# Attention stages of a fused attention and feed-forward kernel issued one step later

## The chip, the cores and the metric

The kernel runs on one core of one Trainium2 chip. The metric is the device time of one execution in microseconds, the median of several runs. Everything below on time comes from one profiled execution of the same program, and times in the trace count from the start of its span.

## The reference

Three stages follow one another. First chunked attention: four batches, eight heads, 768 positions, head size 64. Each chunk of 32 queries sees 8 memory keys and a window of 56 keys (16 to its left, the chunk itself, 8 to its right). Then two feed-forward networks on the 3072 tokens, model size 512, hidden size 2048, the first with a squared ReLU, the second with `h - tanh(h)`.

```python
for c in range(nc):
    k_full = np.concatenate([mem_k, k[:, :, l_start:r_end]], axis=2)
    v_full = np.concatenate([mem_v, v[:, :, l_start:r_end]], axis=2)
    scores = scale * np.matmul(q_c, k_full.transpose(0, 1, 3, 2))
    a = np.exp(scores - np.max(scores, axis=-1, keepdims=True))
    a = a / (np.sum(a, axis=-1, keepdims=True) + 1e-09)
    out[:, :, c_start:c_end] = np.matmul(a, v_full)
x = out.transpose(0, 2, 1, 3).reshape(B * S, H * D)
r = np.maximum(x @ w_in, 0.0)
x = (s * (r * r) + b) @ w_out
h = x @ w2_in
return (h - np.tanh(h)) @ w2_out
```

## The kernel before

The tokens are cut into 8 tiles of 384. All weights stay in SBUF. Every operand of a feed-forward matmul is split into a high and a low part (`w_hi`, `w_lo`, `x_hi`, `x_lo`, `g_hi`, `g_lo`), and each product is three matmuls: high by high, high by low, low by high. The program goes over the 8 tiles for the first network, and then over the 8 tiles for the second.

Each engine has its instructions in an order written out by hand, and engines wait for one another by semaphores. The order of a tile is a list of 18 steps, `STEPS = M + DOWN_LAG`, for 16 slices of the hidden size:

- At step s below 16, TensorE does `up(s)` (lines 295 to 297): 12 matmuls of 128 by 384 into `h_ps`. ScalarE applies the activation (line 443), VectorE computes the value (line 599), ScalarE rounds it to `g_hi` (line 452), VectorE subtracts to `g_lo` (line 609).
- At step s of 2 and more, TensorE does `down(s - 2)` (lines 318 to 320): 12 matmuls into `acc_ps`.

Steps 0 and 1 therefore have an up alone, and steps 16 and 17 a down alone. In tile 0, `up(0)` and `up(1)` are done in the prologue already, slice by slice, and steps 0 and 1 have neither. Tile 0 also splits the first network's weights as it goes: at step s of 1 and more ScalarE writes `w_hi` of slice s + 2 (line 407) and VectorE `w_lo` (line 547), and `up(m)` waits for `w_lo` of slice m.

Into the first seven of the first network's tiles (tiles 0 to 6) the attention for the next tile is woven. A tile has 12 units of attention (4 head pairs by 3 blocks of 128 tokens), taken in 3 quads of 4 units. Each quad goes through these stages, with the step (for quad v) at which they stand in the lists:

- scores, at 6v: TensorE, 128 small matmuls into `att_ps` (line 260). VectorE masks an edge and finds the peaks (lines 557, 560, 562); ScalarE takes the exponentials, half of them in this step and half in the next (line 416), behind the activation and the `g_hi` of the step.
- transposes of the probabilities, at 6v + 2: TensorE, 4 transposes (line 267), which wait for `probs_exp`. VectorE inverts the sums (lines 566, 568) and copies the transposed probabilities to SBUF (line 573), between the value and the `g_lo` of the step.
- contexts, at 6v + 3: TensorE, 128 small matmuls (line 280), which wait for `probsT_copied`. VectorE scales them (line 580).
- second transposes ("the turn"), at 6v + 4: TensorE, 4 transposes (line 287), which wait for `context_scaled`. ScalarE copies them to `x_raw` (line 426), behind the activation and the `g_hi` of the step.

In TensorE's list the attention stage of a step stands behind the up and ahead of the down. The scores of the next quad wait for `context_copied`, the copy to `x_raw` of the quad before. SyncE's loads of later quads (`load_quad`, line 202) wait for `context_ready`.

At the end of a tile ScalarE writes `x_hi` from `x_raw` in four slices (line 429), which waits for the copies of all three quads, and VectorE writes `x_lo` (line 586). Only then both engines drain the tile's accumulators to `y` (lines 463 and 621), which SyncE stores. The next tile's `up(0)` waits for each slice of `x_lo` ahead of the three matmuls that read it; its `down(0)` waits for the drain and for `g_lo` of slice 0. `up(m)` waits for the activation of slice m - 2, as `h_ps` has two halves.

The lists of stages are these, and TensorE, ScalarE and VectorE all go by them:

```python
S_STEPS = {6 * v: v for v in range(QUADS)}
T_STEPS = {6 * v + 2: v for v in range(QUADS)}
C_STEPS = {6 * v + 3: v for v in range(QUADS)}
X_STEPS = {6 * v + 4: v for v in range(QUADS)}
```

Attention for tile 0 itself stands in a prologue with an order of its own, which doesn't use the lists.

Of the kernel before, what the change touches and what calls it, by code (L numbers as in the profile page):

```python
# [31 lines left out]
QUADS = UNITS // QUAD  # L32
# [6 lines left out]
P_SLOTS = 2  # L39
QKV_SLOTS = 9  # L40
S_STEPS = {6 * v: v for v in range(QUADS)}
T_STEPS = {6 * v + 2: v for v in range(QUADS)}
C_STEPS = {6 * v + 3: v for v in range(QUADS)}
X_STEPS = {6 * v + 4: v for v in range(QUADS)}
W_FIRST = 3
W_LAST = [2 * M - 2, 2 * M - 1]
W_POOL = 2 * M - DOWN_LAG - 1
# [3 lines left out]
def build(nc, qkv_in, ident_in, sb_in, w1, w2, out):  # L51
# [4 lines left out]
    with ExitStack() as ctx:  # L56
# [191 lines left out]
        def _(pe):  # L248
            def quad_scores(A, v):
                loaded, count = quad_load(A, v)  # L250
                pe.wait_ge(loaded, 64 * count)
                if not first(A):
                    pe.wait_ge(context_copied, QUADS * A + v)
                sc = scores_at(A, v)
                for i in range(QUAD):
                    q, k, _ = unit_parts(A, QUAD * v + i)
                    for c in range(CHUNKS):
                        for hd in range(2):
                            rows = slice(hd * HDIM, (hd + 1) * HDIM)
                            mm = pe.matmul(sc[c * CHUNK:(c + 1) * CHUNK, hd, i], q[rows, c], k[rows, c],  # L260
                                           start=True, stop=True)
                mm.then_inc(scores_ready, 1)

            def quad_transpose(A, v):
                pe.wait_ge(probs_exp, 2 * (QUADS * A + v + 1))
                for i in range(QUAD):
                    mm = pe.transpose(turned_at(A, v)[:, i // 2, i % 2],  # L267
                                      probs[:, v % P_SLOTS, i].rearrange("p h k -> p (h k)"), ident[:])
                mm.then_inc(probsT_ready, 1)

            def quad_context(A, v):
                pe.wait_ge(probsT_copied, QUADS * A + v + 1)
                at = context_at(A, v)
                for i in range(QUAD):
                    _, _, val = unit_parts(A, QUAD * v + i)
                    for c in range(CHUNKS):
                        for hd in range(2):
                            rows = slice(hd * HDIM, (hd + 1) * HDIM)
                            toks = slice(c * CHUNK, (c + 1) * CHUNK)
                            mm = pe.matmul(at[toks, hd, i], probsT[rows, i, toks], val[rows, c],  # L280
                                           start=True, stop=True)
                mm.then_inc(context_ready, 1)

            def quad_turn(A, v):
                pe.wait_ge(context_scaled, QUADS * A + v + 1)
                for i in range(QUAD):
                    mm = pe.transpose(turned_at(A, v)[:, i // 2, i % 2],  # L287
                                      mixed[:, i].rearrange("p h d -> p (h d)"), ident[:])
                mm.then_inc(context_turned, 1)
# [44 lines left out]
            def tile(T, T0, attend):  # L334
                for s in range(STEPS):
                    if s < M and not (T0 == 0 and s < 2):
                        up(T, T0, s)
                    if attend and s in S_STEPS:
                        quad_scores(T + 1, S_STEPS[s])
                    if attend and s in T_STEPS:  # L340
                        quad_transpose(T + 1, T_STEPS[s])
                    if attend and s in C_STEPS:
                        quad_context(T + 1, C_STEPS[s])
                    if attend and s in X_STEPS:
                        quad_turn(T + 1, X_STEPS[s])
                    if s >= DOWN_LAG:
# [45 lines left out]
        def _(act):  # L392
# [16 lines left out]
            def quad_exp(A, v, half):  # L409
                sl = v % P_SLOTS  # L410
                if half == 0:
                    act.wait_ge(peak_scaled, QUADS * A + v + 1)
                    wait(act, probsT_ready, QUADS * A + v - 1)
                for i in range(2 * half, 2 * half + 2):
                    for hd in range(2):
                        ins = nc.scalar.activation(probs[:, sl, i, hd], scores_at(A, v)[:, hd, i], ACT.Exp,  # L416
                                                   scale=SCALE, bias=neg_max[:, v, hd, i:i + 1],
                                                   accum_out=den[:, v, hd, i:i + 1])
                ins.then_inc(probs_exp, 1)

            def quad_copy(A, v, T=None):
                act.wait_ge(context_turned, QUADS * A + v + 1)
                if v == 0 and T is not None:
                    act.wait_ge(x_lo_ready, KD * (T + 1))
                dst = x_flat[:, v * QUAD * P:(v + 1) * QUAD * P].rearrange("p (b c) -> p b c", b=2)
                nc.scalar.activation(dst, attention_banks(A, v)[:, :, 2 * P:4 * P], ACT.Copy).then_inc(context_copied, 1)
# [47 lines left out]
            def tile(T, T0, attend, w_first=None, w_step=0):  # L474
                for s in range(STEPS):
# [5 lines left out]
                    if attend and s - 1 in S_STEPS:  # L481
                        quad_exp(T + 1, S_STEPS[s - 1], 1)
                    if attend and s in X_STEPS:
                        quad_copy(T + 1, X_STEPS[s], T)
                    n = None if w_first is None or s >= M or s < w_step else w_first + s - w_step
# [58 lines left out]
        def _(dve):  # L544
# [5 lines left out]
            def quad_peak(A, v):  # L550
                dve.wait_ge(scores_ready, QUADS * A + v + 1)
                sc = scores_at(A, v)
                side = (0, G - 1)[A % 2]
                edges = [i for i in range(QUAD) if (QUAD * v + i) % G == side]
                for i in edges:
                    at = sc[0:CHUNK, :, i, MEM:MEM + LEFT] if side == 0 else sc[P - CHUNK:P, :, i, KEYS - RIGHT:KEYS]
                    ins = nc.vector.tensor_scalar(at, at, MASKED, None, ALU.add)
                ins.then_inc(scores_masked, 1)
                dve.wait_ge(scores_masked, QUADS * A + v + 1)
                nc.vector.tensor_reduce(peak[:, v], sc, mybir.AxisListType.X, ALU.max).then_inc(peak_found, 1)  # L560
                dve.wait_ge(peak_found, QUADS * A + v + 1)
                nc.vector.tensor_scalar(neg_max[:, v], peak[:, v], -SCALE, None, ALU.mult).then_inc(peak_scaled, 1)

            def quad_invert(A, v):
                dve.wait_ge(probs_exp, 2 * (QUADS * A + v + 1))
                nc.vector.tensor_scalar(den_eps[:, v], den[:, v], EPS, None, ALU.add).then_inc(den_added, 1)
                dve.wait_ge(den_added, QUADS * A + v + 1)
                nc.vector.reciprocal(rden[:, v], den_eps[:, v]).then_inc(den_inverted, 1)

            def quad_turned_copy(A, v):  # L570
                dve.wait_ge(probsT_ready, QUADS * A + v + 1)
                wait(dve, context_ready, QUADS * A + v)
                nc.vector.tensor_copy(probsT[:].rearrange("p (b u) q -> p b u q", b=2), turned_at(A, v))\
                    .then_inc(probsT_copied, 1)

            def quad_scale(A, v):
                dve.wait_ge(den_inverted, QUADS * A + v + 1)
                dve.wait_ge(context_ready, QUADS * A + v + 1)
                wait(dve, context_turned, QUADS * A + v)
                nc.vector.tensor_tensor(mixed[:].rearrange("p u h d -> p h u d"), context_at(A, v),  # L580
                                        rden[:, v].unsqueeze(3).to_broadcast([P, 2, QUAD, HDIM]), ALU.mult)\
                    .then_inc(context_scaled, 1)
# [48 lines left out]
            def tile(T, T0, attend, w_first=None, w_step=0):  # L631
                for s in range(STEPS):
                    if s < M:
                        value(T, T0, s)
                    if attend and s in S_STEPS:
                        quad_peak(T + 1, S_STEPS[s])
                    if attend and s in T_STEPS:
                        quad_invert(T + 1, T_STEPS[s])
                        quad_turned_copy(T + 1, T_STEPS[s])
                    if attend and s in C_STEPS:  # L640
                        quad_scale(T + 1, C_STEPS[s])
                    if s < M:
# [88 lines left out]
```

## Time and profile before

| what | value |
|---|---|
| median of 3 runs | 1188.28 us (1187.81 to 1188.57) |
| the profiled execution's own time | 1189.67 us |
| its span, first to last instruction | 1187.9 us |
| mean granted TensorE clock in it | 0.999 |
| TensorE busy (PE) | 1149.0 us, 97% of the span |
| weight loads (PEld) | 1077.1 us, 91% |
| VectorE (DVE) busy | 442.6 us, 37% |
| ScalarE (ACT) busy | 413.8 us, 35% |
| GpSimd (POOL) busy | 7.6 us, 1% |

The profiled execution took 1.39 us more than the median of the runs, and 1.8 us of it lie outside the span. Busy time of TensorE is a sum over records whose ends are modelled; consecutive matmuls overlap in them.

### The profile page before, as it was taken

How to read it: one execution, taken by the hardware profiler on the slowest of the kernel's cores; microseconds unless marked ns; L12 is line 12 of the kernel's file. 1: busy time of each engine (PE TensorE's matmuls, PEld its weight loads, DVE VectorE, ACT ScalarE, POOL GpSimd, SP SyncE). 2: the span in 40 equal slices, each digit the busy share in tenths (PEclk: the TensorE clock that was granted, in tenths of full speed). 3: DMA queues.
4: the chain of work that ended last, by engine and by line, in shares of the span. 5: the costliest groups of instructions: out<-in, count | busy, mean ns of one | idle time of the engine just before them, and what ended most of it. 6: DMA issues, size and time to landing. Idle time of an engine off the chain costs nothing.

```text
span 1187.9 us, 21042 instructions
## 1 busy us (share of the span) xinstructions
PE 1149.0 (97%) x9024; PEld 1077.1 (91%) x9024; DVE 442.6 (37%) x812; ACT 413.8 (35%) x1042; POOL 7.6 (1%) x7
## 2 busy tenths in 40 slices
PE   4699999999999999999999999999999999999998
PEld 3699999999999999999999999999999999999997
DVE  3465434334343343333456323232323323232322
ACT  3454334334343343433446222232322223232322
POOL 0000000000000000000001100000000000000000
PEclk9999999999999999999999999999999999999999
DMA  8143212113121122120333001010100101010000
GB/s 277 54 167 135 81 46 72 46 46 116 45 72 46 46 78 68 62 73 2 106 126 127 34 1 54 1 54 1 54 1 15 39 1 54 1 54 1 27 1 26
DMA packets 24348, 68.52 MB, mean 58 GB/s; under 512 B 2624, under 2 KB 2752, under 8 KB 24256
## 3 DMA queue, kind: packets, MB, share of 16 engines
q1 hardware_dynamic: 19648, 51.39, 12.5%
q10 hardware_dynamic: 4608, 15.80, 3.9%
q8 instruction: 71, 1.16, 0.4%
q14 instruction: 21, 0.17, 0.0%
HBM read 54.59 MB, written 12.58 MB: 57 GB/s over the span
## 4 chain that ended last, share of the span: by engine, by line
PE 93%; ACT 2%; DVE 1%; issue 1%; ACTq 0%
PE h_ps L297 14%; PE h_ps L295 14%; PE h_ps L296 14%; PE acc_ps L318 8%; PE acc_ps L320 8%; PE acc_ps L327 8%; PE acc_ps L319 8%; PE acc_ps L328 8%; PE acc_ps L326 7%; PE att_ps L280 1%; ACT probs L416 1%; PE att_ps L260 1%; PE att_ps L267 1%; PE att_ps L287 1%; DVE act_tmp L599 1%
## 5 line engine op out<-in xcount | busy, mean ns | idle before, releaser
L295 PE MATMUL h_ps<-x_hi,w_hi 128*128 128x384 f32 x1024 | 346.2, 338 | 5.5 <-DVE x_lo L586 4.7
L297 PE MATMUL h_ps<-x_hi,w_lo 128*128 128x384 f32 x1024 | 345.2, 337 | 0.0
L296 PE MATMUL h_ps<-x_lo,w_hi 128*128 128x384 f32 x1024 | 344.4, 336 | 0.0
L443 ACT ACTIVATE act_tmp<-h_ps 128x384 f32<-128x384 f32 x256 | 125.9, 492 | 513.2 <-PE h_ps L297 513.1
L295 PEld LDWEIGHTS h_ps<-x_hi,w_hi 128*128 128x128 f32 x1024 | 193.3, 189 | 12.6 <-DVE x_lo L586 5.7
L296 PEld LDWEIGHTS h_ps<-x_lo,w_hi 128*128 128x128 f32 x1024 | 193.4, 189 | 4.8
L297 PEld LDWEIGHTS h_ps<-x_hi,w_lo 128*128 128x128 f32 x1024 | 193.3, 189 | 0.0
L318 PE MATMUL acc_ps<-g_hi,w_hi 128*128 128x384 f32 x512 | 179.6, 351 | 0.0
L599 DVE SCALAR_TENSOR_TENSOR act_tmp<-act_tmp,sb_sb 128x384 f32<-128x384 f32 x128 | 79.1, 618 | 256.9 <-ACT act_tmp L443 256.9
L597 DVE TENSOR_TENSOR act_tmp<-h_ps,act_tmp 128x384 f32<-128x384 f32 x128 | 71.3, 557 | 273.5 <-ACT act_tmp L443 273.5
L320 PE MATMUL acc_ps<-g_hi,w_lo 128*128 128x384 f32 x512 | 172.2, 336 | 0.0
L319 PE MATMUL acc_ps<-g_lo,w_hi 128*128 128x384 f32 x512 | 171.8, 336 | 0.0
L328 PE MATMUL acc_ps<-w_hi,g_lo 128*128 128x512 f32 x384 | 151.7, 395 | 0.0
L327 PE MATMUL acc_ps<-w_lo,g_hi 128*128 128x512 f32 x384 | 151.4, 394 | 0.0
L326 PE MATMUL acc_ps<-w_hi,g_hi 128*128 128x512 f32 x384 | 149.3, 389 | 0.0
L452 ACT ACTIVATE g_hi<-act_tmp,sb_sb 128x384 fp32r<-128x384 f32 x128 | 79.0, 617 | 89.9 <-DVE act_tmp L599 89.9
L607 DVE TENSOR_TENSOR g_lo<-act_tmp,g_hi 128x384 fp32r<-128x384 f32 x128 | 73.0, 571 | 75.7 <-ACT g_hi L450 75.7
L318 PEld LDWEIGHTS acc_ps<-g_hi,w_hi 128*128 128x128 f32 x512 | 96.7, 189 | 3.2
L319 PEld LDWEIGHTS acc_ps<-g_lo,w_hi 128*128 128x128 f32 x512 | 96.9, 189 | 0.0
L320 PEld LDWEIGHTS acc_ps<-g_hi,w_lo 128*128 128x128 f32 x512 | 96.5, 189 | 0.0
L609 DVE SCALAR_TENSOR_TENSOR g_lo<-act_tmp,sb_sb,g_hi 128x384 fp32r<-128x384 f32 x128 | 78.8, 615 | 46.3 <-ACT g_hi L452 44.5
L450 ACT ACTIVATE g_hi<-act_tmp 128x384 fp32r<-128x384 f32 x128 | 67.2, 525 | 80.5 <-DVE act_tmp L597 80.5
(62 smaller groups left out, 698.8 us busy)
## 6 DMA issues: line engine op xcount, KB each, us to landing
qkv_sb<-qkv_in SPq DMA_DIRECT2D x93, 320.0 KB, 4.2
w_raw<-w_in ACTq DMA_DIRECT2D x28, 512.0 KB, 3.2
x_scratch<-y SPq DMA_DIRECT2D x8, 768.0 KB, 3.6
x_raw<-x_scratch SPq DMA_DIRECT2D x8, 768.0 KB, 5.9
out<-y SPq DMA_DIRECT2D x7, 768.0 KB, 4.2
w_raw<-w_in SPq DMA_DIRECT2D x2, 512.0 KB, 7.3
qkv_sb<-w_in ACTq DMA_DIRECT2D x2, 512.0 KB, 7.0
out<-y SPq DMA_DIRECT2D x3, 256.0 KB, 2.0
```

What stands on the lines that cost most here:

```text
L295: pe.matmul(h, wh, x_hi[:, k], start=(i == 0), stop=False, skip_group_check=True)
L296: pe.matmul(h, wh, x_lo[:, k], start=False, stop=False, skip_group_check=True)
L297: mm = pe.matmul(h, wl, x_hi[:, k], start=False, stop=(i == KD - 1), skip_group_check=True)
L318: pe.matmul(acc, wh, g_hi[:, sl], start=(m == 0), stop=False)
L319: pe.matmul(acc, wh, g_lo[:, sl], start=False, stop=False)
L320: mm = pe.matmul(acc, wl, g_hi[:, sl], start=False, stop=(m == M - 1))
L326: pe.matmul(acc, g_hi[:, sl, toks], wh, start=(m == 0), stop=False)
L327: pe.matmul(acc, g_hi[:, sl, toks], wl, start=False, stop=False)
L328: mm = pe.matmul(acc, g_lo[:, sl, toks], wh, start=False, stop=(m == M - 1))
L443: nc.scalar.activation(act_tmp[:, m % 2], h_ps[:, m % 2, 0:TILE], ACT.Tanh if second(T0) else ACT.Relu).then_inc(act_done, 1)
L452: ins = nc.scalar.activation(g_hi[:, m % G_SLOTS], act_tmp[:, m % 2], ACT.Identity, bias=b_ap)
L599: ins = nc.vector.scalar_tensor_tensor(out=t, in0=t, scalar=s_ap, in1=t, op0=ALU.mult, op1=ALU.mult)
```

## The change

Three of the four lists get a step more. The transposes of the probabilities, the contexts and the second transposes of every quad stand one step later in tiles 0 to 6, on TensorE, and so do the operations of VectorE and ScalarE that go by the same lists (inversion, copy of the transposed probabilities, scaling, copy to `x_raw`). Scores and exponentials stay where they are. For the three quads the stages are now at steps 0, 3, 4, 5, then 6, 9, 10, 11, then 12, 15, 16, 17. The prologue is the same.

```diff
 S_STEPS = {6 * v: v for v in range(QUADS)}
-T_STEPS = {6 * v + 2: v for v in range(QUADS)}
-C_STEPS = {6 * v + 3: v for v in range(QUADS)}
-X_STEPS = {6 * v + 4: v for v in range(QUADS)}
+T_STEPS = {6 * v + 3: v for v in range(QUADS)}
+C_STEPS = {6 * v + 4: v for v in range(QUADS)}
+X_STEPS = {6 * v + 5: v for v in range(QUADS)}
```

## Rows read from the trace of the kernel before

**Rows 1.** The page: busy time, share of the span and instructions of each engine.

```profile
PE 1149.0 (97%) x9024; PEld 1077.1 (91%) x9024; DVE 442.6 (37%) x812; ACT 413.8 (35%) x1042; POOL 7.6 (1%) x7
```

**Rows 2.** TensorE's waits: who waited for whom, us in total, times, longest.

```profile
PE att_ps L267 <- ACT probs L416: 14.9, 8, 3.1
```

**Rows 3.** Timeline of the prologue's end: start us, us, engine, line [idle before <-releaser].

```profile
38.40 0.72 PEld L287 LDWEIGHTS att_ps<-ident,mixed 128*128 128x128 f32 x4 [1.08 <-DVE mixed L580]
...
41.35 0.29 PEld L295 LDWEIGHTS h_ps<-x_hi,w_hi 128*128 128x128 f32 x1 [2.23 <-DVE x_lo L586]
```

**Rows 4.** Timeline of TensorE, first transposes of tile 1 and of tile 6.

```profile
130.26 0.66 PE L267 MATMUL att_ps<-ident,probs 128*128 128x128 f32 x4 [1.51 <-ACT probs L416]
...
515.00 0.65 PE L267 MATMUL att_ps<-ident,probs 128*128 128x128 f32 x4 [1.42 <-ACT probs L416]
```

**Rows 5.** Timeline of tile 0, steps 2 and 3, TensorE and VectorE.

```profile
48.25 0.34 PE L297 MATMUL h_ps<-x_hi,w_lo 128*128 128x384 f32 x1
...
51.69 0.74 PE L267 MATMUL att_ps<-ident,probs 128*128 128x128 f32 x4 [3.10 <-ACT probs L416]
...
52.61 1.23 DVE L547 TENSOR_TENSOR w_lo<-w_raw,w_hi 128x1024 fp32r<-128x1024 f32 x1 [1.50 <-ACT w_hi L407]
...
55.84 0.34 PE L295 MATMUL h_ps<-x_hi,w_hi 128*128 128x384 f32 x1
```

**Rows 6.** Timeline of TensorE in step 2 of tile 2.

```profile
205.41 0.34 PE L297 MATMUL h_ps<-x_hi,w_lo 128*128 128x384 f32 x1
207.18 0.66 PE L267 MATMUL att_ps<-ident,probs 128*128 128x128 f32 x4 [1.43 <-ACT probs L416]
207.59 0.42 PE L318 MATMUL acc_ps<-g_hi,w_hi 128*128 128x384 f32 x1
```

**Rows 7.** Timeline of VectorE and ScalarE, steps 0 to 2 of tile 2.

```profile
202.85 0.61 DVE L609 SCALAR_TENSOR_TENSOR g_lo<-act_tmp,sb_sb,g_hi 128x384 fp32r<-128x384 f32 x1
...
206.72 0.32 ACT L416 ACTIVATE probs<-att_ps,neg_max 128x64 f32<-128x64 f32 x1
```

**Rows 8.** Timeline of tile 1, step 14: the third quad's transposes and their copy.

```profile
186.04 0.60 PE L267 MATMUL att_ps<-ident,probs 128*128 128x128 f32 x4
...
186.39 0.42 PE L318 MATMUL acc_ps<-g_hi,w_hi 128*128 128x384 f32 x1
...
187.61 0.65 DVE L573 COPY probsT<-att_ps 128x512 f32<-128x512 f32 x1
...
188.41 0.33 PE L320 MATMUL acc_ps<-g_hi,w_lo 128*128 128x384 f32 x1
```

**Rows 9.** Timeline of the end of tile 1: the third quad's turn, split and drain.

```profile
193.56 0.53 PEld L287 LDWEIGHTS att_ps<-ident,mixed 128*128 128x128 f32 x4
...
195.62 1.96 DVE L586 TENSOR_TENSOR x_lo<-x_raw,x_hi 128x384 fp32r<-128x384 f32 x4 [2.31 <-ACT x_hi L429]
...
196.10 0.19 PEld L318 LDWEIGHTS acc_ps<-g_hi,w_hi 128*128 128x128 f32 x1
...
198.18 0.19 PEld L295 LDWEIGHTS h_ps<-x_hi,w_hi 128*128 128x128 f32 x1
...
198.55 1.02 DVE L621 COPY y<-acc_ps 128x384 f32<-128x384 f32 x2 [0.97 <-PE acc_ps L320]
```

**Rows 10.** Timeline of tile 2, step 4: the first quad's turn and its copy.

```profile
216.99 0.60 PE L287 MATMUL att_ps<-ident,mixed 128*128 128x128 f32 x4
...
218.89 0.58 ACT L426 ACTIVATE x_raw<-att_ps 128x512 f32<-128x512 f32 x1
```

**Rows 11.** The page's DMA issues: KB each, median us to landing.

```profile
qkv_sb<-qkv_in SPq DMA_DIRECT2D x93, 320.0 KB, 4.2
```

**Rows 12.** Groups of instructions, shapes apart: busy us, mean ns | idle before.

```profile
L586 DVE TENSOR_TENSOR x_lo<-x_raw,x_hi 128x384 fp32r<-128x384 f32 x64 | 31.5, 551 | 18.6 <-ACT x_hi L429 18.6
```

**Rows 13.** Windows: stretch, its us, busy us of five engines, granted clock, DMA, GB/s.

```profile
52.10:55.40 3.30, 3.30 (x13) 3.30 (x12) 2.75 (x6) 1.86 (x4) 0.00 (x0) 0.51 0.10 38
205.58:207.18 1.60, 0.17 (x2) 0.01 (x1) 0.62 (x1) 1.60 (x10) 0.00 (x0) 1.00 0.00 0
```

## Prediction

> **What bounds the kernel now.** The page first: TensorE is busy 97% of the span, so only what keeps TensorE from issuing can move the time [rows 1]. Then the waits of TensorE alone: the entry that matters is the transposes of the probabilities, which waited eight times on `att_ps` for the exponentials, 14.9 us in all [rows 2]. Up-projections waited for `x_lo` in the prologue only, the last time at 41.35 us [rows 3]. Then the timeline, to see which eight. One is in the prologue, one is in tile 0 (51.69, idle 3.10), and six are the first transposes of tiles 1 to 6, idle 1.51, 1.43, 1.51, 1.42, 1.51 and 1.42, together 8.80 us [rows 4, 5]. The second and third quads of every tile do not wait at all.
>
> Why only the first quad: a step is usually an up (12 matmuls) and a down (12 matmuls), but steps 0 and 1 have no down. The transposes of quad 0 come in step 2, behind three ups and one block of scores, while ScalarE must do eight exponentials in two halves between its activations. In tile 2 the last up matmul starts at 205.41, the last exponential at 206.72, the transposes at 207.18 [rows 6, 7].
>
> **What the change removes.** The transposes of quad 0 move behind `down(0)` and `up(3)`. Weights for twelve matmuls of a down start to load from 196.10 to 198.18 [rows 9], so matmuls follow one another every 0.173 us, and without the wait the transposes would have started at 205.58, and by the undisturbed set of transposes, 186.04 to 186.39, the down would have begun 0.35 us later, at 205.93. It began at 207.59 [rows 6, 8]: 1.66 us lost. That is the idle of the row (1.43) plus 0.23, and the 0.23 is the same in each tile: six waits cost 8.80 + 6 x 0.23 = 10.2 us. The idle column is smaller because the record of a matmul lasts 0.34 us where the next starts after 0.17.
>
> The Trainium skill, "Perfetto Trace Analysis", section "Tensor Engine Instruction (MATMUL, LD_WEIGHTS)", says that TensorE's recorded end is worked out by the profiler, not observed. By recorded ends alone the gain would be 8.8 us; by starts it is 10.2, and I take the starts.
>
> Is the new place free? `down(0)` would start at 205.58; it needs `g_lo` of slice 0, whose instruction starts at 202.85 and takes 0.61 us, and the drained accumulators; VectorE's drain, like ScalarE's, is over by 198.55 + 1.02 = 199.6 [rows 7, 9]. `up(3)` needs activation 1, which ScalarE does before the second half of exponentials. The transposes then come about 209.7, after the last exponential (206.72 + 0.32 and a read of the sum, before 207.2): 2.5 us of slack. The later quads had no wait and get none. No instruction is added, so the moved matmuls cost what they cost.
>
> VectorE's `quad_turned_copy` (and the small inversion) moves with them, behind `value(3)` and ahead of `split_g(3)`, as it stood in step 2: the queue behind it is the same. ScalarE's `quad_copy` moves with the second transposes, still behind its step's activation and `split_g`, and before the next quad's scores one step of cover is gone. In tile 2 the turn starts at 216.99 and the copy ends at 218.89 + 0.58, 2.5 us after [rows 10]; the scores will come a down and an up (4.2 us) after the turn: no wait, but 1.7 us are left. GpSimd has no part in these steps. The contexts release SyncE's loads of later quads, a step (about 4.2 us) later, four of 320 KB with a median of 4.2 us to land [rows 11]. The first scores that need them come eight steps on, over 25 us, so this costs nothing. Without that cover it would be the landing time. The store of the tile stands behind these loads in SyncE's queue, but waits for a drain that comes later still.
>
> **What the change adds, at the end of a tile.** For the third quad the steps are now 15, 16 and 17, and steps 16 and 17 have no up. Two chains have less cover.
>
> First, the context. Its transposes are now followed by one down only. Transposes start at 186.04, the copy by VectorE starts at 187.61 and takes 0.65, to 188.26. One down later TensorE is at 188.58 (last start 188.41 plus 0.17) [rows 8]. Margin 0.3 us: no wait, but a narrow one, and I count nothing. The second transposes of this quad had one down between them and the context before, too (step 15 to 16), and no wait of theirs is listed in these tiles; nothing changes for them.
>
> Second, the next tile's `x_lo`. The second transposes of quad 2 must be copied (ScalarE), split (ScalarE, `x_hi`) and subtracted (VectorE, `x_lo`) before `up(0)` of the next tile. Before, two downs covered this; now one. Weights of the turn start to load at 193.56, the first subtraction starts at 195.62 and takes 0.55 [rows 9, 12], so the first slice is there at 196.17, or 2.61 us after the turn began. One down later the weight load of the next matmul stands at 196.10, 2.54 us after [rows 9]. So `up(0)` waits about 0.07 us, plus the hand-over. Bounds: nothing, if the records blur it; and from the prologue, where the same chain from the turn's weight load to that of the first up took 41.35 - 38.40 = 2.95 us, at most 2.95 - 2.54 = 0.41 us [rows 3]. The prologue's four weight loads of the turn took 0.72 us where the tile's took 0.53, so the tile's own row is nearer, and I take 0.1. Seven boundaries (tiles 0 to 6): 0.7 us, between 0 and 2.9. Slices 1 to 3 follow every 0.47 us, TensorE uses one in 0.52: no further wait. ScalarE's and VectorE's drains stand behind this split and slip by about 1.1 us at most; nobody waits for them for 5 us.
>
> **Tile 0 is a case of its own.** There the up after `down(0)` needs the weights of slice 3, whose split by VectorE ends at 52.61 + 1.23 = 53.84, and nothing on that path waits for the transposes. Before, TensorE stood still from 48.42 to 51.69, and in the 3.3 us that followed the granted clock was 0.51, that is 1.2 of 2.4 GHz; `up(3)` began at 55.84 [rows 5, 13], its end at 57.92. After: `down(0)` from 48.42 to 50.50, a wait to about 54.0 for the weights, then `up(3)` and the transposes. At full clock that is done at 54.0 + 12 x 0.173 + 0.35 = 56.4 (1.5 us gained). A stretch of 3.3 us at 0.51 does the work of 1.7 us, so with the fall it is done 1.6 us later, at 58.0 (0.1 us lost). The new gap, 50.5 to 54.0, is as long as the one that the clock fell after (3.3 us); the gaps of 1.6 us in the other tiles left it at 1.00 [rows 13]. By the nearest row I count the fall as staying: 0.1 us lost.
>
> **Sum.** -10.2 + 0.7 + 0.1 = -9.4 us. The profiled execution took 1189.67 us (span 1187.9), which would become 1180.3; the median of the runs is 1.4 lower, 1188.28, and the forecast stands on that: 1178.9 us, 0.8% faster.
>
> **The rivals.**
> (a) The context is late in steps 15 to 16. The margin is 0.3 us; if the copy came 0.5 us past it in each of seven tiles, 3.5 us come back: 1178.9 + 3.5 = 1182.4. For it: the narrow margin; against: the same three instructions in the same order stand in step 14 of the trace.
> (b) The wait moves whole to the tile boundary. If `up(0)` had to stand until all four slices of `x_lo` were there (195.62 + 1.96 = 197.58, 1.48 us past 196.10), seven boundaries give 10.4 back: 1188.28 - 10.2 + 10.4 + 0.1 = 1188.6, no change. Against: TensorE waits slice by slice.
> (c) The wait moves to `down(0)` (activations or drains later than I read): also about 1188 to 1189, no change. Against: 2 us of slack.
> (d) Slower: the gaps at the boundaries bring down the clock. Tiles 1 to 6 kept the clock through gaps of 1.6 us, tile 0 lost it after one of 3.3; this rival decides once `up(0)` waits longer than the first. With seven gaps of 1.6 and seven stretches of 3.3 us at half clock, 1.6 us lost in each: 1188.28 - 10.2 + 0.1 + 7 x 3.2 = 1200.6. Against: my gap is 0.1, its upper bound 0.41. The Trainium skill, "TensorE: Matmul & The Clock Gate", section "Why this matters for your kernels", warns of idle gaps between bursts of matmuls that put the clock back; tile 0's row agrees, and the rows of tiles 1 to 6 show gaps that did not.
>
> **How the numbers follow.** Forecast with its own bounds, 78%: from 1188.28 - 10.2 - 1.5 = 1176.6 (no boundary wait, tile 0 without its fall) to 1188.28 - 10.2 + 2.9 + 0.1 = 1181.1. Rival (a) 8%, (b) 5%, (c) 3%, (d) 4%, and 2% for a gain beyond 1176.6. The range goes from 1176.6 to 1182.4, the price of (a). Faster by over 0.2% (about 2.4 us, what a measurement here can tell from no change): 78 + 8 + 2 = 88%. Within 0.2%: 8%. Slower: 4%.
>
> **What would show it.** In the changed profile TensorE's waits for the exponentials should list the prologue's only, and not the six of 1.4 to 1.5 us. Tile 0 should show an up waiting for `w_lo` for about 3.4 us, with the granted clock behind it deciding 1.5 us. A new entry, up waiting for `x_lo`, should have seven cases of 0.1 us or so; cases of 0.4 or more make the upper bound true, and of 1.4 make (b) true. A context that waits for the copy of the probabilities speaks for (a). From one first transpose to the next, tile to tile, the period should be 1.5 to 1.6 us shorter.

## The result and the profile after

The changed kernel takes 1178.6 us, the median of 4 runs (1177.18 to 1179.0), against 1188.42 us before (4 runs, 1187.81 to 1189.43). The ratio is 0.9914, with a 95% interval of 0.9897 to 0.9932: faster by 9.8 us, 0.8%. The forecast was 1178.9 us.

First the page of the changed kernel, whose profiled execution took 1179.0 us: the span, and the busy time of each engine.

```profile
span 1177.2 us, 21042 instructions
PE 1146.8 (97%) x9024; PEld 1075.6 (91%) x9024; DVE 443.0 (38%) x812; ACT 413.4 (35%) x1042; POOL 7.6 (1%) x7
```

The same instructions are there as in [rows 1], and every engine's busy time is nearly the same. What changed is what TensorE waits for. This is the view of its waits: total us, times, longest.

```profile
PE h_ps L295 <- DVE x_lo L586: 4.7, 3, 1.8
PE h_ps L295 <- DVE w_lo L547: 4.1, 2, 3.3
PE att_ps L267 <- ACT probs L416: 3.1, 1, 3.1
```

The transposes of the probabilities waited 14.9 us in eight places [rows 2]; on `att_ps` one wait is left, that of the prologue. A wait of 3.3 us for `w_lo` has come, in tile 0; the other one of that line, 0.8 us in the prologue, was there before. The 4.7 us for `x_lo` are the three in the prologue: the wait at a tile's end is too short to be listed as idle.

Step 3 of tile 2, in the timeline of TensorE (start, duration, line): the place where the first quad's transposes now stand.

```profile
206.82 0.34 PE L297 MATMUL h_ps<-x_hi,w_lo 128*128 128x384 f32 x1
207.00 0.60 PE L267 MATMUL att_ps<-ident,probs 128*128 128x128 f32 x4
207.35 0.42 PE L318 MATMUL acc_ps<-g_hi,w_hi 128*128 128x384 f32 x1
```

From the last up matmul to the first down matmul it is 0.53 us; it was 2.18 us [rows 6].

The end of tile 1, from the timeline of all engines, answers to [rows 9].

```profile
192.76 0.53 PEld L287 LDWEIGHTS att_ps<-ident,mixed 128*128 128x128 f32 x4
...
194.82 1.97 DVE L586 TENSOR_TENSOR x_lo<-x_raw,x_hi 128x384 fp32r<-128x384 f32 x4 [3.22 <-ACT x_hi L429]
...
195.29 0.34 PE L320 MATMUL acc_ps<-g_hi,w_lo 128*128 128x384 f32 x1
...
195.50 0.19 PEld L295 LDWEIGHTS h_ps<-x_hi,w_hi 128*128 128x128 f32 x1 [0.19 <-issue]
...
195.53 0.41 PE L295 MATMUL h_ps<-x_hi,w_hi 128*128 128x384 f32 x1
...
195.78 0.34 PE L296 MATMUL h_ps<-x_lo,w_hi 128*128 128x384 f32 x1
```

The weight load of `up(0)` stands at 195.50, 2.74 us after that of the turn, where undisturbed loads would have put it at 195.29 ("issue" marks idle time for which the profile names no releaser). TensorE loses little: its last down matmul and first up matmul start 0.24 us apart and not 0.17, and the second up matmul follows after 0.25, because the weights were not loaded ahead. That is 0.07 + 0.08 us.

The span can be cut where TensorE's work repeats: at the first scores of tile 0, and at the first matmul of `up(0)` of tiles 1 to 7. The table shows the stretches between these starts, in us; they add up to the span. The stretch of one of tiles 1 to 6 is called its period below. The starts of `up(0)` of tile 1 and of tile 7, first before, then in the changed kernel:

```profile
121.35 0.33 PE L295 MATMUL h_ps<-x_hi,w_hi 128*128 128x384 f32 x1
...
583.09 0.33 PE L295 MATMUL h_ps<-x_hi,w_hi 128*128 128x384 f32 x1
```

```profile
120.16 0.41 PE L295 MATMUL h_ps<-x_hi,w_hi 128*128 128x384 f32 x1
...
572.33 0.41 PE L295 MATMUL h_ps<-x_hi,w_hi 128*128 128x384 f32 x1
```

| kernel | prologue | tile 0 | tiles 1 to 6 | from tile 7 on | span |
|---|---|---|---|---|---|
| before | 45.43 | 75.92 | 461.74 (6 x 76.96) | 604.8 | 1187.9 |
| changed | 44.03 | 76.13 | 452.17 (6 x 75.36) | 604.9 | 1177.2 |
| difference | -1.40 | +0.21 | -9.57 | +0.1 | -10.7 |

The gain is in tiles 1 to 6. The 1.40 us of the prologue do not belong to the change: its instructions are the same, and over the twelve profiled executions of this study that stretch took 43.6 to 45.8 us, whatever the kernel. Much of it runs at the lower of TensorE's two clocks, and for how long differs: the last matmuls of 128 by 384 in it start 0.32 us apart (as behind the fall in tile 0, from 54.20 to 55.16 us) and not 0.173, up to 43.3 us in the changed kernel's profile and up to 45.0 us in that of the kernel before.

### The profile page after: what moved, and what is told of

Read it like the earlier page. It is cut to its first block, busy times and chain, and to the rows that moved or that the text cites. A ratio compares the mean times of both kernels' runs of the same rounds, so it can differ in the third digit from the quotient of the medians.

```text
span 1177.2 us, 21042 instructions
## 1 busy us (share of the span) xinstructions
PE 1146.8 (97%) x9024; PEld 1075.6 (91%) x9024; DVE 443.0 (38%) x812; ACT 413.4 (35%) x1042; POOL 7.6 (1%) x7
## 4 chain that ended last, share of the span: by engine, by line
PE 96%; ACT 1%; DVE 0%; issue 0%; ACTq 0%
PE h_ps L295 15%; PE h_ps L297 15%; PE h_ps L296 15%; PE acc_ps L318 8%; PE acc_ps L327 8%; PE acc_ps L328 8%; PE acc_ps L319 8%; PE acc_ps L320 8%; PE acc_ps L326 7%; PE att_ps L260 1%; PE att_ps L280 1%; PE att_ps L287 1%; PE att_ps L267 1%; ACT probs L416 0%; DVE w_lo L547 0%
```

## The experiments

Each kernel was compared with the kernel before on the same chip; ratios are to it. The two runs with the weights earlier and the one with the gap filled were made on another chip than the other experiments. Periods and stretches are taken as in the table above, each from one profiled execution.

**The first quad alone.** Only the first quad's stages are moved. The edit is shown against the kernel before.

```diff
-T_STEPS = {6 * v + 2: v for v in range(QUADS)}
-C_STEPS = {6 * v + 3: v for v in range(QUADS)}
-X_STEPS = {6 * v + 4: v for v in range(QUADS)}
+T_STEPS = {3: 0, 8: 1, 14: 2}
+C_STEPS = {4: 0, 9: 1, 15: 2}
+X_STEPS = {5: 0, 10: 1, 16: 2}
```

> Only the first quad of each tile is moved a step later (stages at 0, 3, 4, 5); the second and third quads stay where they stood before (8, 9, 10 and 14, 15, 16). Theory A (the gain is the six waits of the first quad's transposes, 10.2 us, and the last quad's place costs about 0.06 us at each of seven tile ends): the whole gain without that cost, 1178.2 us, no wait of the transposes in tiles 1 to 6, and at the tile ends matmuls that start 0.17 us apart and not 0.23. Rival B (all quads gain from standing later, as their copies and scalings get out of the way of the feed-forward work): part of the gain only, about 1182 to 1185.

Measured: 1178.14 us, ratio 0.9908 (0.9892 to 0.9925). Tiles 1 to 6 take 75.22 us each, so the wait was worth 76.96 - 75.22 = 1.74 us a tile, 10.4 us in six. The end of tile 1 in TensorE's timeline:

```profile
195.89 0.33 PE L320 MATMUL acc_ps<-g_hi,w_lo 128*128 128x384 f32 x1
196.07 0.33 PE L295 MATMUL h_ps<-x_hi,w_hi 128*128 128x384 f32 x1
```

With two downs behind the turn there is no delay (0.18 us). Against the changed kernel the period is 75.36 - 75.22 = 0.14 us shorter: the price of the last quad's place, at each boundary. Theory A holds, rival B does not. The medians, 1178.14 and 1178.6, are too close to show 0.14 us a tile; the periods do, and the two later runs that move the first quad alone have 75.22 again.

**The other two quads alone.** The mirror: `T_STEPS = {2: 0, 9: 1, 15: 2}`, `C_STEPS = {3: 0, 10: 1, 16: 2}`, `X_STEPS = {4: 0, 11: 1, 17: 2}`.

> The mirror of the run before: the second and third quads are moved a step later, the first quad stays (0, 2, 3, 4). Theory A: no gain and 0.4 us of cost, 1188.8 us; the six waits of 1.4 to 1.5 us stay, and the tile ends show 0.23 us between the last down matmul and the first up matmul. Rival B: 1182 to 1185.

Measured: 1188.95 us, ratio 1.0001 (0.9992 to 1.0010). Tiles 1 to 6 take 77.05 us each, 0.1 longer than before, and TensorE's waits have the old entry:

```profile
PE att_ps L267 <- ACT probs L416: 15.0, 8, 3.1
```

So the move of the second and third quads gains nothing and costs 0.1 us a tile. All of the gain is the first quad's.

**The exponentials together.** The steps of before, but ScalarE does both halves in the step of the scores.

```diff
                         quad_exp(T + 1, S_STEPS[s], 0)
-                    if attend and s - 1 in S_STEPS:
-                        quad_exp(T + 1, S_STEPS[s - 1], 1)
+                        quad_exp(T + 1, S_STEPS[s], 1)
```

> The steps are those of before (6v + 2, 6v + 3, 6v + 4), but ScalarE does both halves of a quad's exponentials in the step of its scores, ahead of the next activation. Theory A (the wait is there because the second half of the exponentials stands behind activation 1 and its g_hi): the last exponential of tile 2 ends 1.5 us sooner, at about 205.4, the wait is gone or under 0.2 us in tiles 1 to 6, and the time is 1177 to 1179. In tile 0 the gap is cut in two (transposes at about 50.0, then the weights at about 54), so the clock may hold there. Rival C (ScalarE's queue as a whole is the limit in steps 0 to 2, and the wait only changes its place: activation 1 is now 1.3 us late and up(3) or down(1) waits for it): 1185 to 1188.

Measured: 1176.99 us, ratio 0.9901 (0.9887 to 0.9916), the lowest of the study. Step 2 of tile 2, ScalarE and TensorE:

```profile
200.39 0.35 ACT L416 ACTIVATE probs<-att_ps,neg_max 128x64 f32<-128x64 f32 x1
...
200.68 0.53 ACT L443 ACTIVATE act_tmp<-h_ps 128x384 f32<-128x384 f32 x1
...
200.97 0.60 PE L267 MATMUL att_ps<-ident,probs 128*128 128x128 f32 x4
```

The last exponential starts at 200.39 and the transposes start 0.18 us behind the last up matmul (200.79), as they would without any wait. Before, the last exponential started 1.31 us after the last up matmul (206.72 and 205.41 [rows 6, 7]); now it starts 0.40 us ahead of it. The period is 75.26 us. So the wait came from the place of the second half behind activation 1 and its `g_hi`, and the wait of activation 1 that this brings costs TensorE at most 0.04 us a tile (75.26 against 75.22 with the first quad alone). Rival C does not hold. Tile 0 takes 74.50 us here and not 76.13; the runs on tile 0 further down are about that.

**The last turn behind the down.** The changed kernel, with the turn of step 17 issued after `down(15)`.

```diff
-                    if attend and s in X_STEPS:
+                    late = s == STEPS - 1
+                    if attend and s in X_STEPS and not late:
                         quad_turn(T + 1, X_STEPS[s])
                     if s >= DOWN_LAG:
                         down(T, T0, s - DOWN_LAG)
+                    if attend and s in X_STEPS and late:
+                        quad_turn(T + 1, X_STEPS[s])
```

> The changed kernel, but in step 17 the second transposes of the last quad stand behind down(15) and not ahead of it, so that nothing covers the chain from them to x_lo. Theory A (that chain is 2.6 us from the weight load of the turn to the first slice of x_lo, and 2.54 us of it were hidden): TensorE stands still for about 2.1 us at each of seven tile ends, 7 x 2.1 = 14.7 us, 1193.3 us, at full clock. Rival D (such gaps bring down the granted clock): 1.6 us more at each, 1204 us, with the clock at half for some 3 us behind each tile end. If the chain were longer than read (0.4 us, as in the prologue), 1196.

Measured: 1199.15 us, ratio 1.0085 (1.0070 to 1.0100), between the two forecasts. The end of tile 2 in TensorE's timeline, and two windows of the profile, the one behind this tile end and the one behind tile 0 (stretch, its us, busy us of PE, PEld, DVE, ACT and POOL, granted clock, DMA share, GB/s):

```profile
274.69 0.60 PE L287 MATMUL att_ps<-ident,mixed 128*128 128x128 f32 x4
277.27 0.41 PE L295 MATMUL h_ps<-x_hi,w_hi 128*128 128x384 f32 x1 [1.98 <-DVE x_lo L589]
```

```profile
277.40:281.00 3.60, 3.60 (x19) 3.16 (x22) 2.06 (x5) 1.13 (x3) 0.00 (x0) 0.55 0.20 82
...
123.00:127.00 4.00, 4.00 (x83) 3.66 (x83) 3.21 (x9) 1.77 (x4) 0.00 (x0) 1.00 0.42 168
```

The gap is 277.27 - 274.69 less the 0.35 us that the turn takes, 2.23 us, the same at all seven ends. The clock fell behind four of them (tiles 2, 3, 5 and 6) and held behind three (tiles 0, 1 and 4). The periods show it: 77.43 us without a fall, 78.94 to 79.00 with one. The gap is of one length at all seven ends, so its length alone does not decide. The whole chain costs 77.43 - 75.36 = 2.07 us a tile end when it is not covered, 14.5 us in seven (1193.1 us, where theory A has 1193.3), and the four falls some 1.55 us each, 6.2 us: 20.7 us, beside 1199.15 - 1178.6 = 20.6 between the medians. Theory A is right on the chain (2.07 us against 2.1; it is not 0.4 us longer), rival D on what such a gap may bring, though not at every end.

**The weights of tile 0 earlier.** The first quad alone moved, and the weight splits of tile 0 start a step earlier. This is the second edit; it stands in ScalarE's list and in VectorE's.

```diff
-            tile(0, 0, True, w_first=W_FIRST, w_step=1)
+            tile(0, 0, True, w_first=W_FIRST, w_step=0)
```

> Only the first quad is a step later (as in the run with 1178.14 us), and in tile 0 the weight splits start at step 0 and not at step 1, so that slice 3 is split behind the first half of the exponentials. Theory A (in the changed kernel, up(3) of tile 0 stands still for 3.3 us because the split of slice 3 stands behind both halves of the exponentials, and the clock falls behind that gap): the wait for the weights shrinks to under 1 us, the granted clock stays at 1.00 from 45 us on, and 2.5 to 4 us are gained: 1174 to 1176 us. Rival E (the weights' transfers are what is late in tile 0): the wait comes back at up(4) or up(5) and the time stays at 1177.5 to 1178.5.

Measured: 1178.04 us, ratio 0.9906 (0.9891 to 0.9921): no gain over the first quad alone that the medians show; tile 0 took 75.80 us and not 76.07. `up(3)` hardly waits any more (0.15 us), but the next context does. VectorE and TensorE, steps 3 and 4 of tile 0, and a window behind the gap:

```profile
57.56 1.22 DVE L547 TENSOR_TENSOR w_lo<-w_raw,w_hi 128x1024 fp32r<-128x1024 f32 x1 [0.33 <-ACT w_hi L407]
58.71 0.61 DVE L599 SCALAR_TENSOR_TENSOR act_tmp<-act_tmp,sb_sb 128x384 f32<-128x384 f32 x1
...
59.55 0.65 DVE L573 COPY probsT<-att_ps 128x512 f32<-128x512 f32 x1
```

```profile
60.26 1.04 PE L280 MATMUL att_ps<-qkv_sb,probsT 64*32 64x64 f32 x54 [2.19 <-DVE probsT L573]
```

```profile
60.30:63.60 3.30, 3.30 (x71) 3.13 (x72) 3.00 (x5) 1.86 (x4) 0.00 (x0) 0.50 0.87 244
```

The copy of the transposed probabilities now stands behind a weight split and a value on VectorE, and the context waits 2.19 us for it; in this execution the clock fell behind that gap. Theory A was right on the wait that goes and wrong on the gain. Rival E was right that a wait comes back, but not as it said: it is the order of work on VectorE, and on ScalarE ahead of it (the split waits 0.33 us for `w_hi`), not a transfer.

**Exponentials together, weights earlier.** Both of these edits, on the steps of before.

> Exponentials together with the steps of before (as in the run with 1176.99 us), and in tile 0 the weight splits start at step 0. Theory A: the transposes of tile 0 still wait 1.5 us for the exponentials, the up behind them (1.1 us for the weights) no longer waits, 1.1 to 1.3 us are gained: 1175.7 us. Rival E: no gain, 1177.

Measured: 1178.47 us, ratio 0.9912 (0.9897 to 0.9927): the gain did not come. The median is 1.5 us above that of the exponentials together alone, but most of this is not the edit's: in the profiles the prologue is 1.25 us longer (45.21 and 43.96), tile 0 only 0.4 us (74.88 and 74.50). The up behind the transposes no longer waits, but the wait of the run before has come, here with the clock at 1.00 behind it:

```profile
PE att_ps L280 <- DVE probsT L572: 2.2, 1, 2.2
```

```profile
56.80:60.20 3.40, 3.39 (x79) 3.30 (x80) 3.10 (x5) 1.95 (x4) 0.00 (x0) 1.00 0.79 239
```

Neither theory said so. In both runs the earlier splits held back the copies that share VectorE with them; no run tried another order.

**The gap of tile 0, filled.** The changed kernel, with 16 matmuls of 128 by 128 ahead of `up(3)` in tile 0, into a part of `h_ps` that nothing reads.

```diff
+            def fill(n):
+                for _ in range(n):
+                    pe.matmul(h_ps[:, 1, TILE:512], w_hi[:, 0, 0:P], x_hi[:, 0, 0:P], start=True, stop=True,
+                              skip_group_check=True)
             def up(T, T0, m):
+                if T0 == 0 and m == 3 and first(T):
+                    pe.wait_ge(act_done, 2)
+                    fill(16)
```

> The changed kernel with 16 more matmuls of 128 by 128 into an unused part of a bank of h_ps, issued in the gap ahead of up(3) of tile 0; nothing reads them. They are extra work. Theory A (the clock falls behind the idle gap, and the fall costs 1.6 us there): the up starts when it did, the clock holds at 1.00, and the time is 1.6 us less, 1177.0 us. Rival F (what the clock does in tile 0 has nothing to do with that gap): no difference, 1178.6, and the fall is still there.

First tile 0 of the changed kernel: TensorE's timeline, and windows ahead of and behind the gap's end.

```profile
48.91 0.34 PE L320 MATMUL acc_ps<-g_hi,w_lo 128*128 128x384 f32 x1
52.51 0.44 PE L295 MATMUL h_ps<-x_hi,w_hi 128*128 128x384 f32 x1 [3.26 <-DVE w_lo L547]
```

```profile
52.40:53.60 1.20, 1.09 (x6) 1.10 (x7) 0.58 (x2) 0.58 (x2) 0.00 (x0) 1.00 0.00 0
53.70:57.10 3.40, 3.40 (x14) 3.31 (x13) 2.63 (x5) 1.57 (x3) 0.00 (x0) 0.51 0.41 154
```

Then the same place with the gap filled.

```profile
51.04 1.90 PE L303 MATMUL h_ps<-x_hi,w_hi 128*128 128x128 f32 x16
54.43 0.44 PE L295 MATMUL h_ps<-x_hi,w_hi 128*128 128x384 f32 x1 [1.50 <-DVE w_lo L555]
```

```profile
54.40:58.00 3.60, 3.57 (x22) 3.54 (x23) 2.59 (x4) 2.06 (x3) 0.00 (x0) 1.00 0.47 146
```

`up(3)` starts 8.65 us after the first scores of the tile, against 8.48 in the changed kernel, so the weights come about when they did; the 16 matmuls fill about half of the gap, and 1.50 us of it stay idle. The clock held, and tile 0 took 74.77 us and not 76.13: 1.4 us less, with more work in it. That is what theory A says, but it rests on one profile of each. The kernel with the last turn behind the down had the same gap, unfilled, in its tile 0, and a clock of 1.00 behind it:

```profile
54.24 0.44 PE L295 MATMUL h_ps<-x_hi,w_hi 128*128 128x384 f32 x1 [3.26 <-DVE w_lo L550]
```

```profile
54.30:58.00 3.70, 3.70 (x23) 3.67 (x24) 2.68 (x4) 2.06 (x3) 0.00 (x0) 1.00 0.45 142
```

Its tile 0 took 76.65 us, of which 2.07 are the cost of its uncovered tile end: 74.58 without them. One of the four timed runs of the changed kernel itself (1178.99 us) has a mean granted clock of 1.000 over its span, where a fall to half for 3.4 us would leave 0.9986; by that, the clock held there too. So the fall and its price are real (76.13 against 74.6 to 74.8 us), but that filling the gap prevents it is not shown: the clock can hold without it. Rival F is not excluded. The median, 1178.26 us, ratio 0.9909 (0.9892 to 0.9925), does not show a gain against 1178.6: its own runs lie 1.7 us apart, and in the profiled execution the prologue alone took 45.78 us, against 44.03, and tiles 1 to 6 took 75.42 us each, against 75.36.

**Both cures.** The first quad a step later and the exponentials together.

> Both cures of the wait: the first quad stands a step later (0, 3, 4, 5) and ScalarE does both halves of the exponentials together. In tiles 1 to 6 there is no wait left to win: periods of 75.2 us as with either cure alone. Tile 0 tells two reasons apart. Theory A (the tile with the exponentials together was 1.6 us shorter, 74.5 and not 76.1 us, because its still time was cut in two gaps of 1.5 to 1.8 us behind which the clock held): now the gap is one again, about 3.3 us ahead of up(3), the clock may fall as in the changed kernel, and tile 0 takes 75.5 to 76.1 us; about 1178 us. Rival G (it was shorter because the exponentials stand together, whatever the gaps): tile 0 takes 74.5 us or less, and the time is 1176.5 us.

Measured: 1179.03 us, ratio 0.9921 (0.9907 to 0.9935). Tiles 1 to 6 take 75.22 us, as expected. Tile 0 takes 76.54 us, 0.4 more than the upper forecast, with one gap and a fall behind it:

```profile
52.11 0.44 PE L295 MATMUL h_ps<-x_hi,w_hi 128*128 128x384 f32 x1 [3.24 <-DVE w_lo L546]
```

```profile
54.00:56.00 2.00, 2.00 (x9) 1.91 (x8) 1.59 (x2) 0.67 (x2) 0.00 (x0) 0.50 0.59 221
```

With the exponentials together and the steps of before, there were two gaps in tile 0, of 1.79 - 0.17 and 1.48 - 0.17 us, and the clock was 1.00 behind both:

```profile
48.56 0.66 PE L267 MATMUL att_ps<-ident,probs 128*128 128x128 f32 x4 [1.45 <-ACT probs L416]
...
52.45 0.44 PE L295 MATMUL h_ps<-x_hi,w_hi 128*128 128x384 f32 x1 [1.15 <-DVE w_lo L546]
```

```profile
52.40:56.00 3.60, 3.55 (x78) 3.21 (x79) 3.34 (x7) 2.06 (x3) 0.00 (x0) 1.00 0.42 146
```

Rival G does not hold: the exponentials' place alone does not make tile 0 shorter. Theory A fits: with one gap the clock fell, with two it did not. Over all profiles, it fell behind a single gap of 3.3 to 3.4 us in tile 0 in six of seven, and in neither of the two with two gaps of 1.3 and 1.6 us.

**The two best, side by side.** The exponentials together, and the changed kernel, once more on one chip.

> The kernel with the exponentials together and the steps of before, once more, beside the changed kernel on one chip. From the stretches of the profiles (tile 0 shorter by 1.6 us, six periods by 0.1 us each, the last attention tile's end by 0.1) it should be 2.3 us ahead of the changed kernel; if the clock behind tile 0 falls in some executions here too, 0.7 us or less.

> The changed kernel itself, for that comparison: 1178.6 us, tile 0 of 76.1 us when the clock falls in it and 74.5 to 74.8 us when it holds.

Measured: 1177.52 us (1177.20 to 1178.30), ratio 0.9908 (0.9894 to 0.9921), and 1179.64 us (1178.02 to 1181.78), ratio 0.9925 (0.9911 to 0.9938). The medians are 2.1 us apart, as the stretches said, but the intervals overlap. Such a lead is expected from the stretches, not shown by the medians. Tile 0 took 74.48 us in the one and 77.30 in the other, longer than the 76.13 of the first profile. There the clock was already down when `up(3)` began:

```profile
51.60:58.20 6.60, 5.53 (x19) 5.43 (x20) 4.11 (x7) 2.30 (x5) 0.00 (x0) 0.50 0.22 79
```

In this execution the clock was at half for the 6.6 us of the window, and in the first profile for some 3.4. So, against the 74.77 us of the filled kernel, the fall behind the same gap cost 1.4 us in one execution and 2.5 us in another.

## Why the prediction was right, point by point

- **The six waits.** Put at 10.2 us. The mechanism was right, as the first quad alone and the exponentials together both show; the size is 10.4 us (1.74 us a tile). Counting from start to start, and not by the idle column (8.8 us), was the right reading. One step in it is loose: of the 0.23 us beyond the idle column only 0.17 is the overlap of a matmul's record with the next start; the other 0.06 is that the transposes behind the wait took 0.41 us to the next matmul (207.18 to 207.59) and the undisturbed ones 0.35 [rows 6, 8].
- **The tile ends.** Put at 0.1 us each, between 0 and 0.41. Measured 0.14 (75.36 - 75.22). The first slice came 2.61 us after the turn's weight load as read in [rows 9, 12] (194.82 + 0.55 - 192.76); the hand-over to TensorE then took 0.13 us, and the weights that could not be loaded ahead cost 0.08.
- **The third quad's context.** Put at nothing, with a margin of 0.3 us. In tile 0 its weights start to load 0.39 us after the copy ends. The 0.25 us of idle ahead of that load is the same at the first and second quads, where 2.47 us lie between copy and load (3.23 at the first quad of tile 0), so it is no wait for the copy, and tiles 1 to 6 show the same: rival (a) did not come.

```profile
113.55 0.65 DVE L573 COPY probsT<-att_ps 128x512 f32<-128x512 f32 x1
...
114.59 0.70 PEld L280 LDWEIGHTS att_ps<-qkv_sb,probsT 64*32 64x32 f32 x64 [0.25 <-issue]
```

- **Tile 0.** Put at 0.1 us lost, with the clock's fall staying. Measured 0.2 lost (75.92 to 76.13), but that stretch ends with a tile end, for which 0.14 has to go: some 0.1 is left. The wait of 3.10 us for the exponentials became one of 3.26 us for the weights, and the clock fell behind either. For the case that it holds, the forecast had 1.5 us gained; with the gap filled, tile 0 took 75.92 - 74.77 = 1.15 us less than before, its tile end included, and the kernel with the last turn behind the down comes to 75.92 - 74.58 = 1.3 us. That the fall stays was the likelier case and not a sure one.
- **The rest.** `down(0)` did not wait (rival c), `up(0)` did not stand for four slices (rival b), and from tile 7 on the time is 604.9 us against 604.8. The forecast's -9.6 us for tiles 1 to 6 (-10.2 and six times 0.1) stands beside -9.57, and its 0.2 for tile 0 with its end beside 0.21. So the sum, -9.4, is right by the stretches. That the medians lie 9.8 us apart, and the forecast only 0.3 us from 1178.6, is in part luck: the prologue alone moves by some 2 us from one execution to the next.
- **Rival (d)** did not come, as the first matmul of `up(0)` was only 0.07 us late. But its mechanism is real: with gaps of 2.23 us at the same place the clock fell behind four of seven. The forecast had placed the point only between 1.6 and 3.3 us, and had priced all seven as falling.

## What to carry to other kernels

A wait that shows up once per tile, at the first of several equal stages, was cured here by moving that one stage, or by moving what it waits for forward; moving its siblings too only used up cover at the tile's end. Work out a wait's worth from start to start on the engine that sets the time, and look for what the freed engine meets next: here, in tile 0, the next wait was as long as the one removed. Where still time cannot be removed, two short gaps can be cheaper than one long one, since the fall of the clock behind the long gap, where it came, cost 1.4 to 2.5 us (76.13 and 77.30 against the 74.77 us of tile 0 with the gap filled). Where the clock held behind the long gap, there was nothing to choose between them (74.6 and 74.5 us).

## What the runs showed of the hardware that was not expected

Equal gaps of TensorE, at equal places, had different ends: 2.23 us at seven tile ends of one execution led to a fall of the granted clock to half four times and to none three times, at about 1.55 us each. A gap of 2.4 us ahead of a context in tile 0 was followed by a fall in one kernel (weights earlier, first quad moved) and by none in the other (weights earlier, exponentials together). Gaps of 1.3 to 1.7 us were never followed by one in the executions looked at. Behind the gap of 3.3 to 3.4 us in tile 0 the clock fell in the kernel before, in both profiles of the changed kernel, with the first quad alone, with the other two alone and with both cures, but held in the profile of the kernel with the last turn behind the down. So in these executions the length of a gap did not by itself decide; what does is left open. A fall could begin 1.2 us after matmuls had started again (changed kernel, first profile: 52.51 and 53.7) or within the gap (second profile, where `up(3)` starts at 52.67). The prologue, with the same instructions, took between 43.6 and 45.8 us in the twelve profiled executions; this is why medians of kernels that differ by 1 us say less than the stretches of their traces.
